# A gate matrix laid out expert by expert through DRAM scratch, in a kernel of retention, feed-forward and routed experts

**Trace summary.** The page is one execution under the profiler, slowest core; times in us unless marked ns, Lnnn a source line. Parts: engine busy times, 40 slices in busy tenths (PEclk is TensorE's granted clock), DMA queues, the critical chain, the costliest instruction groups (busy, mean ns, idle before and its releaser), DMA issues.

```text
span 767.2 us, 14494 instructions
## 1 busy us (share of the span) xinstructions
PE 756.8 (99%) x4912; PEld 693.0 (90%) x4913; DVE 474.1 (62%) x944; ACT 243.4 (32%) x438; POOL 147.8 (19%) x174
## 2 busy tenths in 40 slices
PE   9999999999999999999999999999999999999995
PEld 6888899999999999999999999999989899998984
DVE  3457877766745688887468888876763532443220
ACT  2445453443333323232343222334112330422111
POOL 3578233433200000000001000000032113030211
PEclk9999999999999999999999999999999999999999
DMA  9999122122124212123543212150233523150000
GB/s 208 231 227 188 49 63 80 44 82 82 42 83 159 75 43 80 52 71 112 158 118 96 67 57 82 41 207 1 84 104 132 180 69 119 35 173 15 30 27 16
DMA packets 102098, 72.48 MB, mean 94 GB/s; under 512 B 46366, under 2 KB 87710, under 8 KB 101920
## 3 DMA queue, kind: packets, MB, share of 16 engines
q1 hardware_dynamic: 82928, 51.77, 25.8%
q0 software_dynamic: 4544, 16.33, 6.2%
q10 hardware_dynamic: 14576, 3.74, 2.8%
HBM read 63.14 MB, written 9.74 MB: 95 GB/s over the span
## 4 chain that ended last, share of the span: by engine, by line
PE 95%; SPq 2%; DMA 1%; POOL 0%; issue 0%; DVE 0%; ACT 0%; POOLq 0%; ACTq 0%; DVEq 0%
PE wide L1690 26%; PE bank L1718 19%; PE bank L2423 14%; PE bank L279 13%; PE wide L454 11%; PE bank L893 2%; PE wide L960 2%; PE wide L927 1%; PE bank L454 1%; PE bank L950 1%; DMA v_nat<-in_v_dram 1%; SPq L629 1%; PE wide L327 1%; PE bank L858 1%; PE wide L1765 1%; DMA q_nat<-in_q_dram 1%
## 5 line engine op out<-in xcount | busy, mean ns | idle before, releaser
L279 PE MATMUL bank<-xTh,expert_whl 128*128 128x384 f32 x320 | 82.1, 335 | 0.0
L2423 PE MATMUL bank<-expert_whl,hTh 128*128 128x512 f32 (+1 forms) x256 | 79.9, 393 | 0.0
L454 PE MATMUL wide<-xs,wh_up 128*128 128x384 f32 x308 | 78.5, 336 | 0.0
L1192 ACT ACTIVATE hh<-hid 128x384 fp32r<-128x384 f32 x48 | 25.2, 526 | 130.7 <-DVE hid L1354 130.7
L1690 PE MATMUL wide<-x1h,wh_up 128*128 128x384 f32 x192 | 65.3, 340 | 0.0
L1690 PE MATMUL wide<-x1h,wl_up 128*128 128x384 f32 x192 | 64.7, 337 | 0.0
L1690 PE MATMUL wide<-x1l,wh_up 128*128 128x384 f32 x192 | 64.7, 337 | 0.0
L1690 PE MATMUL wide<-x2h,wh_up 128*128 128x384 f32 x192 | 64.4, 336 | 0.2 <-DVE hid L1354 0.2
L1690 PE MATMUL wide<-x2h,wl_up 128*128 128x384 f32 x192 | 64.4, 335 | 0.0
L1690 PE MATMUL wide<-x2l,wh_up 128*128 128x384 f32 x192 | 64.3, 335 | 0.0
L2320 DVE SCALAR_TENSOR_TENSOR hTl<-bank,hTh 128x384 fp32r<-128x384 f32 x40 | 22.1, 557 | 61.6 <-ACT hTh L2231 61.6
(11 more groups left out here) (350 smaller groups left out, 1619.5 us busy)
## 6 DMA issues: line engine op xcount, KB each, us to landing
expert_raw<-in_moe_w_dram SPq DMA_DIRECT2D x12, 1024.0 KB, 5.4
raw_up<-in_moe_w_a_dram SPq DMA_DIRECT2D x36, 256.0 KB, 3.3
raw_up<-in_moe_w_b_dram SPq DMA_DIRECT2D x36, 256.0 KB, 3.9
raw_out<-in_moe_w_out_dram SPq DMA_DIRECT2D x36, 256.0 KB, 2.7
q_nat<-in_q_dram SPq DMA_DIRECT2D x16, 256.0 KB, 5.9
k_nat<-in_k_dram SPq DMA_DIRECT2D x29, 128.0 KB, 5.6
x_rows<-x POOLq DMA_DIRECT2D x2, 1548.0 KB, 6.7
v_nat<-in_v_dram ACTq DMA_DIRECT2D x22, 128.0 KB, 5.4
```

What stands on the lines that cost most here:

```text
L279: ins = pe.matmul(self.ps_h[j % 4][:, 0:WIDE], w, self.xT[not lead][part == 1][:, t, :], start=(n == 0), stop=(n == 3 * KD - 1), skip_grou ...
L454: last = pe.matmul(ps[:, 0:HALF], w[par][:, at], xs[:, X_OF[n], part, c, :], start=(start and last is None), stop=(stop and c == 1 and w i ...
L1192: act.activation(hh[par][:, half * HALF:half * HALF + HALF], hid[half][:, :], ACT.Copy).then_inc(s_hh, 1)
L2423: ins = pe.matmul(ps, a, w, start=(first and made == 0), stop=(last and made == 3 * len(left) - 1))
```

**Timings so far.**

| | us |
|---|---|
| median of 3 runs | 769.54 (769.34 to 769.64) |
| the profiled execution's own time | 769.05 |
| its span, first to last instruction | 767.2 |
| VectorE (DVE) busy | 474.1 |
| ScalarE (ACT) busy | 243.4 |
| GpSimd (POOL) busy | 147.8 |

**Reference program.**

```python
# retention: 4 x 8 heads, 576 positions, head width 64
scores = scale * q @ k.T ; ret = scores * gamma ** (i - j) for i >= j ; attn = ret @ v
x = attn.transpose(0, 2, 1, 3).reshape(2304, 512)
# feed-forward, 512 -> 1536 -> 512
x = ((x @ w_a) * (x @ w_b)) @ w_out
# routed experts: E = 8, 512 -> 1024 -> 512, one expert per token
logits = x @ w_gate + modality_bias[modality_id]          # w_gate is [512, 8]
e_idx = argmax(logits, axis=1)
gate_w = softmax(logits)[range(N), e_idx]
out[e_idx == e] = gate_w * (relu(x @ w1[e]) @ w2[e])
```

**Patch.** A scratch tensor `wg_rows` of 8 x 512 elements is added in DRAM. SyncE writes the gate matrix into it, transposed, by one transfer whose pieces are single elements. GpSimd waits for that transfer and fills `wg_all`, now laid out as [partition, expert, column], from the scratch. The dot products read contiguous columns.

```diff
 def build(...):
     x2_rows = nc.dram_tensor("x2_rows", [N, ROW], F32).ap()
+    wg_rows = nc.dram_tensor("wg_rows", [E, DM], F32).ap()
...
-    wg_all = ex.at("wg_all", [P, DM, E], ex.GATE)
+    wg_all = ex.at("wg_all", [P, E, DM], ex.GATE)
...
+    s_wgt = sem("s_wgt")
...
     @block.sync
     def _(sp):
         sp.dma_start(wg[:, :, :], w_gate.rearrange("(t p) e -> p t e", p=P)).then_inc(s_small, 16)
+
+        sp.dma_start(wg_rows, w_gate.rearrange("d e -> e d"), allow_slow_non_contiguous=True).then_inc(s_wgt, 16)
         sp.dma_start(bias_sb[:, :], bias.rearrange("m e -> (m e)").partition_broadcast(P)).then_inc(s_small, 16)
...
         pool.wait_ge(s_x2, TILES * FB)
-        pool.dma_start(wg_all[:, :, :], w_gate.partition_broadcast(P)).then_inc(s_wga, 16)
+        pool.wait_ge(s_wgt, 16)
+        pool.dma_start(wg_all[:, :, :], wg_rows.partition_broadcast(P)).then_inc(s_wga, 16)
...
                 dve.tensor_tensor_reduce(unread[g + 1][:, i, :], rows_of(g)[:, i, 0:DM],
-                                         wg_all[:, :, bass.ds(e, 1)].rearrange("p d o -> p (d o)"), 1.0, 0.0,
+                                         wg_all[:, e, :], 1.0, 0.0,
                                          ALU.mult, ALU.add, accum_out=dotted[:, i, bass.ds(e, 1)]).then_inc(s_dot, 1)
```

More of the change, by code:

```diff
@@ L139, in build @@
             attention_and_ffn(nc, block, sb, sem, bank, wide, cst, ident, s_cst, s_late, onehot, ones, strict,
-                              q, k, v, w_a, w_b, w_out, modality, w_gate, bias, consts, x2, x2_rows, s_row, w1, w2, ex)
+                              q, k, v, w_a, w_b, w_out, modality, w_gate, bias, consts, x2, x2_rows, wg_rows, s_row,
+                              w1, w2, ex)
             routed_experts(block, sb, sem, bank, cst, ident, onehot, ones, strict, w1, w2, x2_rows, s_row, ex, out)
@@ L362, in attention_and_ffn @@
 def attention_and_ffn(nc, block, sb, sem, bank, wide, cst, ident, s_cst, s_late, onehot, ones, strict,
-                      q, k, v, w_a, w_b, w_out, modality, w_gate, bias, consts, x2, x2_rows, s_row, w1, w2, ex):
+                      q, k, v, w_a, w_b, w_out, modality, w_gate, bias, consts, x2, x2_rows, wg_rows, s_row,
+                      w1, w2, ex):
     xs = ex.at("xs", [P, PRODUCTS, 2, KD // 2, HALF], ex.X, F32R)
@@ L491, in attention_and_ffn @@
     feed_forward(block, sb, sem, bank, cst, ident, onehot, ones, strict,
-                 w_a, w_b, w_out, modality, w_gate, bias, x2, x2_rows, x, s_xl, s_row, w1, w2, ex,
+                 w_a, w_b, w_out, modality, w_gate, bias, x2, x2_rows, wg_rows, x, s_xl, s_row, w1, w2, ex,
                  raw_up, raw_out, s_raw, s_rawo, load_up, load_down, wh_up, wl_up, wh_out, wl_out,
```

**After the run.** The edit cost 4.7% of the run time.

| | before | changed |
|---|---|---|
| median of 4 runs, us | 769.44 (768.56 to 769.64) | 805.47 (801.62 to 810.21) |
| profiled execution: own time, span, us | 769.05, 767.2 | 810.21, 808.4 |
| mean granted TensorE clock, share of full speed | 0.998 | 0.974 |
| TensorE busy, us | 756.8 | 765.8 |
| VectorE busy, us | 474.1 | 426.1 |

The changed kernel takes 1.047 times as long (95% interval 1.041 to 1.054). The lines named here have moved down by 3 to 7: L950 of before is L953, L1428 is L1435.

What follows compares the result with a forecast made beforehand. TensorE, busy 99% of the span, was taken to bound the kernel; with at most 0.2 us to gain and the transfer largely within slack, the sum stayed 769.5 us. Predicted 769.6 us, range 768.8 to 779.

Steps and rivals of the forecast that it cites:

- The gain: Dot products on VectorE: contiguous columns may halve them, some 50 us over both groups; at most 0.2 us reaches the end.
- The length of the transfer: Single-element transfer on SyncE's queue, from about 66 us: 13 us on sixteen engines or 26 us on eight, at 51 ns.
- the slower case: Eight engines, 75 ns per DRAM write: transfer ends near 112, block 2 splits 13 us late, 782 us; slower outcomes 0.32.
- The sum: Transfer's start at about 66 us plus its length, giving its end on SyncE's queue.
- the ends of 87, 100 and 112 us: Forecast ends of the transfer: sixteen engines at 51 ns, eight at 51 ns, eight at 75 ns per element.
- The wait: Weight block 2's load, behind the transfer on SyncE's queue, can land 12 us later, about 102.5, before TensorE stops.
- The engines: Eight destination rows spread the transfer over eight DMA engines, 512 elements each; no row of the profile showed it.

**Why the prediction was wrong.**

The main cause. One transfer of 4096 elements of four bytes wrote them into DRAM side by side, each four bytes behind the last. It ran for some 42 us, during which the core moved about 11 GB/s, held up the loads on both queues, and left TensorE idle for 31.8 us and at a lower clock for part of the stretch. With that transfer alone added, and nothing using its result, the kernel took 800.35 us against 769.1. With the same elements written 32 bytes apart it took 770.65 us, a ratio of 1.0001.

Point by point:

- The gain. The prediction said that the dot products may halve, some 50 us of VectorE's time, of which at most 0.2 us can reach the end. Right. One fell from 1192 to 686 ns and VectorE's busy time by 48.0 us. With the contiguous dot products alone, laid out by a copy on GpSimd, the kernel took 769.45 us, a ratio of 1.0001 (0.9992 to 1.001). TensorE, busy for 99% of the span, waited 0.2 us for VectorE before and after.
- The length of the transfer. The prediction priced an element at 51 ns, thus 13 to 26 us, done by 100 us at the latest. This step failed in size. In the packet records the transfer lasts from about 67 to 109.0 us, 42 us, or some 81 ns for each of 512 elements if eight engines share it (an estimate); the slower case that the prediction named, 75 ns and an end near 112, was near. SyncE's next issue came free only at 106.0 us, and the transfers issued behind it ran into the same stall: 11.3 us for the issue of a weight load at 108.3. The price was taken from the modality ids, 2304 pieces of eight bytes that landed in 7.3 us. They too are written side by side, but into SBUF. The runs show where the price does not carry over: at 4 bytes' distance in DRAM. The same 4096 elements into SBUF landed in 3.8 to 7.0 us for each quarter of them (770.0 us), and into DRAM 512 bytes apart they held the next issue for 9.4 us instead of 37.7 (769.16 us).
- The sum has a gap as well: the ends of 87, 100 and 112 us are 8 us later than an issue at 66 us plus 13, 26 and 38 us give, and no row is named for these 8 us. They made the slower case look better than its price: 66 plus 38 ends at 104.
- The wait. The prediction held that the only load that can be late is that of weight block 2, with 12 us of slack. This is the step that failed in kind: by this path even the measured end at 109 us gives only about 780 us (a landing near 112, 10 us past the slack; an estimate), where 805 were measured. It followed the queue on which the transfer stands and left out the other queue. ScalarE's loads of v for retention share the DMA engines: one issued at 65.7 us landed at 96.1, where such loads took 2.8 to 6.7 us before, and TensorE had used them 5 to 8 us after they landed. It waited 11.9 us for them by name, and 12.0 us in one piece, up to 115.3 us, in which the trace shows no releaser. What that last piece waited for stays open. A transfer of 16 KB on the instruction queue that began at 106.0 us took 7.5 us and the next, at 117.7, took 5.7 us, where those of the kernel before took 0.9 to 1.4 us, so instructions held up in the same way are a likely reading, not a shown one.
- The clock was left out. While TensorE idled in pieces, its granted clock alternated between full speed and half (2.4 and 1.2 GHz), 0.66 in the mean of the stretch from 70 to 126 us, and the same matmuls took 24.2 us of busy time instead of 15.0. That is 9.2 of the 41.2 us by which the span grew; the other 32 are idle time.
- The engines. In the prediction's slower case the eight rows of the destination spread the transfer over eight engines. The Trainium skill (DMA: Bandwidth & Descriptors, on why a DMA increments its semaphore by 16) says that the engines used must divide the slowest dimension of both sides, which gives eight. The trace agrees as far as packets can be counted: 4104 more than before for 4096 elements in eight rows, and 4112 with 512 columns outermost, so 8 and 16 beyond the elements. But eight engines are not the cause: with the same eight rows and the same 4104 packets, and elements 512 bytes apart, the ratio is 0.9996.

The Trainium skill (DMA: Bandwidth & Descriptors, Specifications) says that transfers under 512 bytes make the DMA engine read, modify and write. No run here shows the read or the write back. What the runs do show is that size alone does not set the price: elements of four bytes at 32, 64 or 512 bytes' distance are all far under that size and cost the kernel nothing that is measured, while the same elements at 4 bytes' distance cost 31 us. That neighbours fall into one stretch of DRAM which is read and written back whole, one element after the other, would explain both; it is a guess that no run tests.

Two more observations fit. With half of the elements the queue was stopped for 21.0 instead of 37.7 us, and the kernel took 782.87 us, 13 us more than before instead of 31. And issued at 97 us by ScalarE, after all loads of retention, the same transfer cost nearly as much (799.4 us), now by the weight loads of the next blocks. With the columns named first, so that consecutive elements go 2048 bytes apart, the whole change took 769.6 us, ratio 0.9998 (0.9986 to 1.001). That run changes the outer dimension, and so the number of engines, along with the order, so it shows a cure and not the cause; the cause rests on the runs in which only the distance was changed.

**What to carry to other kernels.**

A small transfer is priced by its pieces and by where they are written, not by its bytes: 16 KB of single floats put side by side into DRAM cost 31 us by themselves and 36 us in the whole change, and with the loop order turned at most about one. What a slow transfer delays is everything on the DMA engines, so look for the loads with the least slack on every queue, not for the next load on its own. Relief for an engine that the bottleneck waits 0.2 us for is worth at most 0.2 us, so such a change can hardly gain and can lose by what it adds.

**What the runs showed of the hardware.**

- Writes of four bytes into DRAM by one transfer stopped the queue behind it for 37.7 us at 4 bytes' distance, 14.6 at 32, 9.5 at 64 and 9.4 at 512 (length of the next issue on that queue; 0.5 us without the transfer). Where between 4 and 32 bytes it turns was not measured, nor what happens with pieces of another size.
- The stall is common: a load on ScalarE's queue took 30.4 us beside it, where 2.8 to 6.7 us were usual, and with the transfer on ScalarE's queue a load on SyncE's took 43.4 us.
- The stall is made of few packets: in the changed kernel most of the four-byte packets took 9 ns, and 385 of over 0.3 us (up to 6.0 us) made up 316 us of packet time. With 512 bytes between the elements 28 took over 0.3 us, 11.7 us together.
- A sum of products over 512 contiguous floats takes 686 ns on VectorE, and 1192 ns where one operand is read in steps of 32 bytes; with GpSimd idle, turning the 128 x 4096 table in SBUF takes it 8.3 us.
